# Batch 1's spatial product from seven products of quarters

**Trace summary.** How to read it: one execution, slowest core, us unless ns; L and a number is a source line. 1 busy time by engine, 2 the same in 40 slices (tenths; PEclk the granted TensorE clock), 3 DMA queues, 4 the chain that set the end, 5 groups by cost and what they waited for, 6 DMA issues and landing times.

```text
span 458.8 us, 6919 instructions
## 1 busy us (share of the span) xinstructions
PE 453.8 (99%) x2593; PEld 392.1 (85%) x2593; DVE 198.8 (43%) x503; ACT 159.8 (35%) x417; POOL 139.4 (30%) x152
## 2 busy tenths in 40 slices
PE   8999999999999999999999999999999999999997
PEld 6788888899888888888888888888999998899986
DVE  7778886496532114211105112228981154114220
ACT  6888986454411112111103111225512224312112
POOL 7546869975334322200004000004750003300000
PEclk9999999999999999999999999999999999999999
DMA  8867786850422210000000000103000100100012
GB/s 290 310 219 246 254 236 200 214 158 1 137 91 93 69 47 23 1 0 0 1 0 1 0 0 17 53 23 104 1 1 0 70 0 2 69 1 0 1 45 92
DMA packets 15619, 35.25 MB, mean 77 GB/s; under 512 B 1792, under 2 KB 4192, under 8 KB 15584
## 3 DMA queue, kind: packets, MB, share of 16 engines
q1 hardware_dynamic: 15296, 34.53, 23.0%
q10 hardware_dynamic: 288, 0.26, 0.2%
HBM read 31.59 MB, written 3.19 MB: 76 GB/s over the span
## 4 chain that ended last, share of the span: by engine, by line
PE 96%; DMA 2%; SPq 1%; DVE 1%; ACT 0%; issue 0%; DVEq 0%
PE ps L414 26%; PE ps L415 26%; PE ps L416 26%; PE ps L1302 6%; PE ps L1351 5%; PE ps L1317 4%; PE ps L1372 4%; DMA kk<-in_k_pairs 2%; DVE wc_0l L409 0%; DVE A_l L1161 0%; ACT A_h L828 0%; ACT wc_0h L402 0%; DVE xs L1189 0%; SPq L496 0%; SPq L522 0%
## 5 line engine op out<-in xcount | busy, mean ns | idle before, releaser
L1210 DVE SCALAR_TENSOR_TENSOR R_l<-ps,R_h 128x512 fp32r<-128x512 f32 x36 | 24.9, 692 | 124.6 <-ACT R_h L852 124.6
L852 ACT ACTIVATE R_h<-ps 128x512 fp32r<-128x512 f32 x36 | 21.4, 595 | 126.8 <-PE ps L416 126.8
L709 POOL TENSOR_TENSOR UT_l<-xsum,UT_h 128x512 fp32r<-128x512 f32 x12 | 16.9, 1419 | 132.4 <-ACT UT_h L843 132.4
L753 ACT ACTIVATE prob<-prob,neg_max 128x256 f32<-128x256 f32 (+1 forms) x96 | 45.8, 479 | 6.9 <-DVE neg_max L1019 6.9
L414 PE MATMUL ps<-R_h,wc2a 128*128 128x512 f32 x96 | 37.3, 389 | 0.0
L415 PE MATMUL ps<-R_l,wc2a 128*128 128x512 f32 x96 | 37.3, 389 | 0.0
L416 PE MATMUL ps<-R_h,wc2a 128*128 128x512 f32 x96 | 37.3, 389 | 0.0
L1019 DVE CUSTOM_DVE_ANT_0 prob<-ps,bias 128x256 f32<-128x256 f32 (+1 forms) x96 | 32.8, 397 | 5.3 <-PE ps L1317 5.3
L416 PE MATMUL ps<-wsp_h,Vn_l 128*128 128x384 f32 x96 | 32.1, 334 | 0.0
L414 PE MATMUL ps<-wsp_h,Vn_h 128*128 128x384 f32 x96 | 32.1, 334 | 0.0
L415 PE MATMUL ps<-wsp_l,Vn_h 128*128 128x384 f32 x96 | 32.1, 334 | 0.0
(11 more groups left out here) (163 smaller groups left out, 1139.7 us busy)
## 6 DMA issues: line engine op xcount, KB each, us to landing
vv<-in_v_pairs SPq DMA_DIRECT2D x8, 704.0 KB, 7.0
staged<-in_moe_w_ch SPq DMA_DIRECT2D x22, 256.0 KB, 2.9
kk<-in_k_pairs SPq DMA_DIRECT2D x7, 704.0 KB, 6.7
recip_b<-recip_rows SPq DMA_DIRECT2D x8, 384.0 KB, 6.7
out<-out_sb SPq DMA_DIRECT2D x11, 256.0 KB, 2.0
qT<-in_q_pairs SPq DMA_DIRECT2D x7, 384.0 KB, 4.0
staged<-in_moe_w_spatial SPq DMA_DIRECT2D x9, 256.0 KB, 2.7
staged<-in_moe_w_in SPq DMA_DIRECT2D x8, 256.0 KB, 2.6
```

The source lines that it names most:

```text
L709: pool.tensor_tensor(u, xsum[:, i % 2, :], UT[0][:, d, bass.ds(c * CH, CH)].bitcast(F32), ALU.subtract).then_inc(x2_lo, 1)
L753: act.activation(p, p, ACT.Exp, bias=neg_max[:, i % 2, u, h:h + 1], scale=-1.0, accum_out=den[:, n % 2, j, u, h:h + 1]).then_inc(probs_rea ...
L852: act.activation(R[0][:, f % 3, :], ps[:, 4 + f % 4, :], ACT.Relu).then_inc(ring_hi, 1)
L1210: dve.scalar_tensor_tensor(out=R[1][:, f % 3, :], in0=ps[:, 4 + f % 4, :], scalar=0.0, in1=R[0][:, f % 3, :].bitcast(F32), op0=ALU.max, op ...
```

**Old kernel.**

| | us |
|---|---|
| median of 3 runs | 461.26 (460.76 to 461.46) |
| the profiled execution's own time | 460.62 |
| its span | 458.8 |
| PE busy | 453.8 (99%) |
| DVE busy | 198.8 (43%) |
| ACT busy | 159.8 (35%) |
| POOL busy | 139.4 (30%) |
| chain that ended last, on PE | 96% |

**Task.**

```python
def _moe2_ref(x, w_in, w_spatial, b_spatial, w_out):    # x (2, 768, 512), w_in (512, 1024), w_out (512, 512)
    h = np.maximum(x @ w_in, 0.0)
    u, v = (h[..., :d_ff // 2], h[..., d_ff // 2:])
    mu = np.mean(v, axis=-1, keepdims=True)
    var = np.mean((v - mu) ** 2, axis=-1, keepdims=True)
    v_n = (v - mu) / np.sqrt(var + 1e-06)
    v_s = np.einsum('ts,bsd->btd', w_spatial, v_n) + b_spatial[None, :, None]    # w_spatial (768, 768)
    gated = u * v_s
    return (gated @ w_out).astype(np.float32)
```

**Modification.** The spatial product of batch 1 (768 x 768 by 768 x 512) is cut into quarters and made from seven products of quarters, with sums of quarters on both sides. The four sums of `w_spatial`'s quarters (t1 to t4) are made by GpSimd (t1, t2, t4) and VectorE (t3, between the gates of batch 0), the four of Vn's (s1 to s4) by VectorE behind Vn of batch 1. A sum takes five operations: the sum of the low parts, of the high parts, of both, its high part and its low part; each waits for the one before. Each product is 2 x 9 matmuls, one half for each of two blocks of features. Some results are added up in PSUM (p6 and p7 onto p1, p3 onto p5), with a copy to SBUF by VectorE in between; the rest is added by VectorE in `g_last`. Both halves' u blocks stand ahead of the products, and the second half's u and gT have other places in SBUF. Batch 0 keeps its form.

```diff
...
+        U32_more = region(at_ring)("U32_more", [P, GB, HALF], F32)
...
+        gT2 = [x[:, :, S:S + HALF] for x in UT]
...
+        def quarter(t, m, k):
+            return t[:, KH * k:KH * (k + 1), MH * m:MH * (m + 1)]
+        def places(ut, w, g, v, more):
+            return {"s1": [x[:, 0:KH, FG:FG + MH] for x in w], "s4": [x[:, 0:KH, FG + MH:2 * FG] for x in w],
+                    "s2": [thirds(x) for x in g], "s3": [quarter(v[1], 1, 0), quarter(v[0], 1, 0)],
+                    "t1": [x[:, 0:KH, 0:HALF] for x in ut], "t2": [x[:, 0:KH, HALF:S] for x in ut],
+                    "t3": [more[:, x, 0:KH, :] for x in range(2)],
+                    "t4a": [x[:, 3, 0:S].rearrange("p (t n) -> p t n", t=2) for x in ut],
+                    "t4b": [more[:, x, 3:4, :] for x in range(2)]}
...
+        A = {(m, k): [quarter(x, m, k) for x in Vn] for m in range(2) for k in range(2)}
+        W = {(k, n): [x[:, n, KH * k:KH * (k + 1), :] for x in wsp] for k in range(2) for n in range(2)}
...
+        PRODUCTS = ("p1", "p2", "p6", "p7", "p4", "p5", "p3")
+        BANKS = [dict(x=0, w=1, z=4, y=5), dict(x=2, w=3, z=6, y=7)]
+        def done_of(name, p):
+            return 2 * PRODUCTS.index(name) + p + 1
+        def block_of(m):
+            corner, p = divmod(m, 2)
+            return ((0, p), (0, 2 + p), (1, 2 + p), (1, p))[corner]
+        def gT_of(b, half):
+            return gT2 if (b, half) == (B - 1, 1) else gT1
...
+            def link(ins):
+                links[0] += 1
+                ins.then_inc(t_chain_pool, 1)
+                pool.wait_ge(t_chain_pool, links[0])
+            def combine(name, a, b, op):
+                (hi, lo), (hi32, lo32) = rounded[name], exact[name]
+                link(pool.tensor_tensor(lo32, a[0].bitcast(F32), b[0].bitcast(F32), op))
+                link(pool.tensor_tensor(hi32, a[1].bitcast(F32), b[1].bitcast(F32), op))
+                link(pool.tensor_tensor(lo32, lo32, hi32, ALU.add))
+                link(pool.tensor_copy(hi, lo32))
+                return pool.tensor_tensor(lo, lo32, hi.bitcast(F32), ALU.subtract)
+            wait_pieces(pool, WSP, WSP_END)
+            pool.wait_ge(u_ready, 2 * GB)
+            combine("t1", W[0, 1], W[0, 0], ALU.subtract).then_inc(t_sum_pool, 1)
+            pool.wait_ge(t_sum_pool, 1)
+            combine("t2", W[1, 1], rounded["t1"], ALU.subtract).then_inc(t_sum_pool, 1)
             for t in range(NT):
                 vn_lo_part(1, t)
+            pool.wait_ge(t_sum_pool, 2)
+            for name, part in (("t4a", slice(0, 2)), ("t4b", slice(2, 3))):
+                combine(name, [x[:, part, :] for x in W[1, 0]], [x[:, part, :] for x in rounded["t2"]], ALU.subtract)\
+                    .then_inc(t_sum_pool, 1)
...
-                act.activation(U32[:, f, :], ps[:, 2 + n % 2, 0:HALF], ACT.Relu).then_inc(u_relu, 1)
+                if (b, half) == (B - 1, 1):
+                    act.wait_ge(vn_lo, B * NT)
+                else:
+                    wait(act, s_gate, n - GB + 1)
+                act.activation(u_of(b, half)[:, f, :], ps[:, 2 + n % 2, 0:HALF], ACT.Relu).then_inc(u_relu, 1)
...
+            def g_last():
+                act.wait_ge(y_ready, 2 * (NT // 2))
+                act.wait_ge(u_ready, 2 * B * GB)
+                for m in range(2 * GB):
+                    half, f = block_of(m)
+                    act.wait_ge(s_gate, 2 * GB + m + 1)
+                    act.activation(gT_of(1, half)[0][:, f, :], gate[:, m % 2, :], ACT.Copy).then_inc(g_hi, 1)
...
                 y_tile(o)
             u_part(1, 0)
-            g_part(1, 0)
             u_part(1, 1)
-            g_part(1, 1)
+            g_last()
...
+            def t3_sum():
+                wait_pieces(dve, WSP, WO_END)
+                combine("t3", W[1, 1], W[0, 1], ALU.subtract).then_inc(t_sum_dve, 1)
+            def s_sums():
+                dve.wait_ge(vn_lo, B * NT)
+                dve.wait_ge(vv_ready, B * NT)
+                combine("s1", A[1, 0], A[1, 1], ALU.add).then_inc(s_sum, 1)
+                dve.wait_ge(s_sum, 1)
+                combine("s3", A[0, 0], A[1, 0], ALU.subtract).then_inc(s_sum, 1)
+                dve.wait_ge(y_ready, 2 * (NT // 2))
+                combine("s2", rounded["s1"], A[0, 0], ALU.subtract).then_inc(s_sum, 1)
+                dve.wait_ge(s_sum, 3)
+                combine("s4", A[0, 1], rounded["s2"], ALU.subtract).then_inc(s_sum, 1)
+            def g_last():
+                bias = [b_all[:, half * HALF:(half + 1) * HALF] for half in range(2)]
+                def take(out, p, bank, half, sem):
+                    dve.tensor_tensor(out, ps[:, BANKS[p][bank], 0:HALF], bias[half], ALU.add).then_inc(sem, 1)
+                def finish(m, bank, rest):
+                    half, f = block_of(m)
+                    n, g = 2 * GB + m, gate[:, m % 2, :]
+                    dve.tensor_tensor(g, ps[:, BANKS[m % 2][bank], 0:HALF], rest, ALU.add).then_inc(c_added, 1)
+                    dve.wait_ge(c_added, m + 1)
+                    dve.wait_ge(u_relu, 2 * B * GB)
+                    dve.tensor_tensor(g, g, u_of(1, half)[:, f, :], ALU.mult).then_inc(s_gate, 1)
+                    dve.wait_ge(g_hi, n + 1)
+                    gT = gT_of(1, half)
+                    dve.tensor_tensor(gT[1][:, f, :], g, gT[0][:, f, :].bitcast(F32), ALU.subtract).then_inc(g_lo, 1)
+                for p in range(2):
+                    dve.wait_ge(p_ready, done_of("p1", p))
+                    dve.wait_ge(g_lo, 2 * GB)
+                    take(gate[:, p, :], p, "x", 0, u1_taken)
+                for p in range(2):
+                    dve.wait_ge(p_ready, done_of("p2", p))
+                    dve.wait_ge(u1_taken, p + 1)
+                    finish(p, "z", gate[:, p, :])
+                for p in range(2):
+                    dve.wait_ge(p_ready, done_of("p6", p))
+                    take(U2[p], p, "x", 1, u2_taken)
+                for p in range(2):
+                    dve.wait_ge(p_ready, done_of("p7", p))
+                    dve.wait_ge(g_lo, 2 * GB + p + 1)
+                    take(gate[:, p, :], p, "x", 0, u3_taken)
+                for p in range(2):
+                    dve.wait_ge(p_ready, done_of("p4", p))
+                    dve.wait_ge(u3_taken, p + 1)
+                    finish(2 + p, "y", gate[:, p, :])
+                for p in range(2):
+                    dve.wait_ge(p_ready, done_of("p5", p))
+                    dve.wait_ge(g_lo, 2 * GB + 2 + p + 1)
+                    take(gate[:, p, :], p, "w", 1, p5_taken)
+                    dve.wait_ge(p5_taken, p + 1)
+                    finish(4 + p, "x", gate[:, p, :])
+                for p in range(2):
+                    dve.wait_ge(p_ready, done_of("p3", p))
+                    dve.wait_ge(g_lo, 2 * GB + 4 + p + 1)
+                    dve.wait_ge(u2_taken, p + 1)
+                    finish(6 + p, "w", U2[p])
...
             g_part(0, 0)
+            t3_sum()
             g_part(0, 1)
...
-            g_part(1, 1)
+            s_sums()
+            g_last()
...
+            def s_last():
+                pe.wait_ge(vn_lo, B * NT)
+                pe.wait_ge(s_bias, 2 * GB)
+                pe.wait_ge(vv_relu, B * NT)
+                pe.wait_ge(u_relu, 2 * B * GB)
+                pe.wait_ge(y_copied, 2 * (NT // 2))
+                def product(name, bank, a, w, start, stop):
+                    for p in range(2):
+                        if name == "p6":
+                            pe.wait_ge(u1_taken, p + 1)
+                        if name == "p7":
+                            pe.wait_ge(u2_taken, p + 1)
+                        if name == "p3":
+                            pe.wait_ge(p5_taken, p + 1)
+                        for t in range(KH):
+                            last = three(pe, ps[:, BANKS[p][bank], 0:HALF], [x[:, t, p * P:(p + 1) * P] for x in a],
+                                         [w(x, t) for x in range(2)], start and t == 0, stop and t == KH - 1)
+                        last.then_inc(p_ready, 1)
+                product("p1", "x", A[0, 0], lambda x, t: W[0, 0][x][:, t, :], True, True)
+                product("p2", "z", A[0, 1], lambda x, t: W[1, 0][x][:, t, :], True, True)
+                pe.wait_ge(s_sum, 3)
+                pe.wait_ge(t_sum_pool, 2)
+                product("p6", "x", rounded["s2"], lambda x, t: rounded["t2"][x][:, t, :], False, True)
+                pe.wait_ge(t_sum_dve, 1)
+                product("p7", "x", rounded["s3"], lambda x, t: rounded["t3"][x][:, t, :], False, True)
+                pe.wait_ge(t_sum_pool, 4)
+                product("p4", "y", A[1, 1], T4, True, True)
+                product("p5", "w", rounded["s1"], lambda x, t: rounded["t1"][x][:, t, :], True, True)
+                pe.wait_ge(s_sum, 4)
+                product("p3", "w", rounded["s4"], lambda x, t: W[1, 1][x][:, t, :], False, True)
+                if b == 1 and half == 0:
```

(80 more changed lines are left out.)

**Estimate beforehand.** It took TensorE to bound the kernel where the change acts: 3.1 us removed against waits of 0.7 + 0.8 + 0.8 + 1.35 = 3.65 us, 0.5 us slower, so 462.0 us, range 461.0 to 464.0.

**Effect.** The kernel now needs 1.8% more time.

The kernel takes 470.0 us (median of 4 runs, 468.75 to 470.22) against 461.36 before (460.76 to 461.86): ratio 1.0184, 95% interval 1.0170 to 1.0198. It is slower by 8.6 us; 462.0 was predicted.

The account below looks back on a forecast made before the run.

Parts of the forecast that it names:

- Eighteen matmuls fewer remove 3.1 us, the most to be gained: Batch 1's spatial product on TensorE: 126 matmuls (21.9 us) replace 144 (25.0 us), taking at most 3.1 us off the path.
- The last relu costs 0.7 us: Before the first product, TensorE waits for the last u block's relu: 0.49 us uncovered, about 0.7 with the handoff.
- VectorE's 2.3 us for a block bring waits of 0.8 us before p7 and of 0.8 and 1.35 us before p3's halves: In the seven products, VectorE finishes blocks slower than TensorE's 1.57 us half products, so p7 and p3's halves start late.
- The sums of quarters lie off the path: GpSimd's t1 and t2, about 30 us, end near 383, beside Vn's first low part, with little slack; no cost counted.
- GpSimd a tenth slower costs TensorE up to 2 us among the V tiles: Warning on the little slack of t1 and t2 before batch 1's fourth V tile: slower GpSimd delays TensorE up to 2 us.
- A loss of 0.5 us in all: Whole kernel: waits of 3.65 us against 3.1 removed, 0.5 us slower; chances 0.13 faster, 0.45 within 0.2%, 0.42 slower.

**Why the prediction was wrong.**

**The main cause.** The change lost 8.6 us because GpSimd's sums of quarters, which read SBUF, held up VectorE's operations with two inputs in SBUF, and VectorE then held up TensorE. With GpSimd's sums left out and everything else in place the kernel took 461.16 us, 1.0010 of before. With each of them replaced by memsets of the same tiles, which keep GpSimd busy over the same stretch and read nothing, it took 461.51. So it is the reading that makes the loss; the rest of the change comes out nearly even.

**How it works, in the trace.** Beside GpSimd's sums of 1152 elements (2.9 us each) VectorE's gate multiply and low part of 384 elements mostly took 2.35 to 2.44 us for 0.56, and each ended 0.4 us behind a GpSimd operation, also the two that took only 0.74 and 0.92 because they began shortly before its end: VectorE stood still until that operation was over. The bias addition, which has one input in PSUM, kept 0.55. The Trainium skill, SBUF — State Buffer, section Who interferes with whom, states that a VectorE instruction with two SBUF inputs contends with a GpSimd instruction that reads SBUF, and not with one that only writes it. It calls the ports that the two share an exclusive lock, and says that the order of issue decides who blocks. The trace and the run with memsets agree: 2.4 us beside GpSimd's sums, 0.56 beside the memsets, and ends behind the GpSimd operation that had begun first.

**Where it reached TensorE.** At two places. The gates of batch 0's second half, beside t1 and t2, ended 4.8 us late (380.7 for 375.9 without GpSimd's sums); ScalarE, which has their high parts ahead of batch 1's V tiles in its order, was late with these, and TensorE waited 2.0 us. Then VectorE's four sums of Vn's quarters, the first two of them beside GpSimd's t4, took 27.6 us (399.06 to 426.70) for 18.5; they ended 7.4 us behind the start of the first product, the third product (p6) waited 1.55 us for an addition that stood behind them, and the fourth (p7) 2.04. Either part costs by itself: without t1 and t2 alone the kernel took 465.57 us, without t4 alone 463.28.

**What the waits brought along.** Behind the two waits of 2.0 us the granted clock (a share of full speed) fell, to 0.76 and 0.81 over 4 us each among the V tiles and to 0.66 behind p7's. Within these stretches matmuls ran at the lower of the clock's two levels, 1.2 GHz for 2.4: those of 384 columns started 0.32 us apart for 0.17. That is 3 of the 9.3 us by which the profiled span grew (seven distances of 0.43 for 0.23 and ten of 0.32 for 0.17). Other runs give the same size. Without t4 the wait of 2.0 us among the V tiles stayed and no fall came behind it: 2.1 us more than with all of GpSimd's sums out. Without t1 and t2 two of four runs kept a clock of 1.00 and took 464.4 and 464.9 us, 3.5 more; the two at 0.996 took 466.2 and 466.4. By this estimate the waits alone make 5.6 us of the loss and the clock about 3. With both waits filled with matmuls the clock held there, and fell instead at p6, whose wait grew to 2.4; the time came to 468.49. Which waits of this length bring the fall, these runs don't tell: the same kernel had it in some runs and not in others.

**The prediction, step by step.**

- *Eighteen matmuls fewer remove 3.1 us, the most to be gained.* Right. With GpSimd's sums and VectorE's low part of the last gates left out, the kernel took 459.1 us, 1.9 less than before by the ratio of 0.9958: 3.1 less about 1.2 for the first product's wait for the last relu.
- *The last relu costs 0.7 us.* The mechanism was right, the size is 0.94 us of idle time, about 1.2 with the matmul's end and the slower first matmul behind it.
- *VectorE's 2.3 us for a block bring waits of 0.8 us before p7 and of 0.8 and 1.35 us before p3's halves.* Right in kind. Without GpSimd's sums they are 0.55, 0.48 and 0.9 us of idle time, each about 0.24 more on the path; with the relu's wait about 3.85 us, where 3.65 was reckoned. And it is VectorE's work that makes them: with its low part left out all three went.
- *The sums of quarters lie off the path.* This is the step that failed. It asked whether GpSimd would be in time, and GpSimd was: t1 and t2 ended at 378.1, not 383, and GpSimd then idled for 6.65 us. It didn't ask what GpSimd's work does to VectorE, and gave the gates of batch 0's second half and VectorE's own four sums no cost. The gates came to end 4.8 us late and the sums took 9.1 us more, and both reached TensorE: 8.6 us, where the step had nothing. Its VectorE durations came from a stretch in which GpSimd was idle; they held for the products, where it is idle again, and not beside its sums. The warning that "GpSimd a tenth slower costs TensorE up to 2 us among the V tiles" named the right place and the wrong engine. The trace of the kernel before had the price in one place, batch 0's first gate block, beside GpSimd's low parts of w_out. There the multiply took 1.07 us and the low part 0.97 for 0.56, and the low part ended (339.52) 0.4 us behind GpSimd's last operation (339.11):

```profile
336.89 1.07 DVE L1262 TENSOR_TENSOR gate<-gate,U 128x384 f32<-128x384 f32 x1
338.55 0.97 DVE L1265 TENSOR_TENSOR gT_l<-gate,gT_h 128x384 fp32r<-128x384 f32 x1 [0.59 <-ACT gT_h L901]
```
```profile
333.21 5.90 POOL L409 TENSOR_TENSOR wo_l<-staged,wo_h 128x512 fp32r<-128x512 f32 x4
```

- *A loss of 0.5 us in all.* About right for the change without GpSimd's sums: 461.16 us against 460.98 for the kernel before in the same comparison, a ratio of 1.0010.

**What to carry to other kernels.**

Work moved to GpSimd isn't free for VectorE: beside a GpSimd that reads SBUF back to back, each VectorE operation with two SBUF inputs waited here for the end of a GpSimd operation, however short it was itself, so long GpSimd operations beside short VectorE ones are a bad mixture (2.4 us for 0.56 here). Take durations for a forecast from a stretch in which the same neighbours are at work, and follow each engine that the new work slows, not only the one that does it. And before matmuls are traded for vector work, compare what the vector engine needs for a result (2.3 us a block here) with what TensorE needs for it (1.57): where the first is longer, the saved matmuls can turn into waits, as they did here.

**What the runs showed of the hardware.**

- GpSimd loses little where VectorE loses much: its operations of 1152 elements took 2.68 us alone and 2.87 beside VectorE's gates, where VectorE's went from 0.56 to 2.4. Where both ran sums of 768 elements, VectorE's took 2.5 us for 0.96; GpSimd's took 1.86 to 2.44.
- VectorE's CAST, with one SBUF input, is slowed too: 1.20 us for 0.69 beside GpSimd's sums of t4, and two of four beside the memsets, 0.96 for 0.69 and 0.80 for 0.56. The Trainium skill, SBUF — State Buffer, section Who interferes with whom, has casts among the operations that can enter a mode with two ports, and then contend with GpSimd; the two beside the memsets agree.
- A wait of TensorE costs more than its idle time in the trace: about 0.16 us for the end of the matmul before it and 0.08 for a slower first matmul (0.25 us to the next start for 0.17), 0.24 us in all, five times over in the products.
